# A gated linear attention: the decays' squares placed two units ahead, the old state added in PSUM, and fewer identity products

**Trace summary.** The page is one execution under the profiler, slowest core; times in us unless marked ns, Lnnn a source line. Parts: engine busy times, 40 slices in busy tenths (PEclk is TensorE's granted clock), DMA queues, the critical chain, the costliest instruction groups (busy, mean ns, idle before and its releaser), DMA issues. The chain is left out here.

```text
span 2569.3 us, 41296 instructions
## 1 busy us (share of the span) xinstructions
PE 2368.6 (92%) x14170; PEld 2237.0 (87%) x14171; DVE 1161.4 (45%) x2533; ACT 747.6 (29%) x1293; POOL 188.1 (7%) x176
## 2 busy tenths in 40 slices
PE   0398888999999999999999999999999999599998
PEld 0266666789999999999999999999999999488897
DVE  6787888554443333333333333333333322665543
ACT  4465666441112112111112111112112122344322
POOL 0000000000101101101101001011011000022221
PEclk9888889889999999999999999999999999699999
DMA  3012121110000000000000000000000011434210
GB/s 125 24 44 88 31 87 42 46 37 25 25 0 25 25 0 24 24 0 24 3 21 24 0 24 24 0 24 24 0 24 25 0 44 38 143 117 133 80 38 21
DMA packets 44717, 96.81 MB, mean 38 GB/s; under 512 B 4101, under 2 KB 26651, under 8 KB 44640
## 3 DMA queue, kind: packets, MB, share of 16 engines
q1 hardware_dynamic: 40672, 84.97, 9.7%
q0 software_dynamic: 3968, 10.82, 1.3%
HBM read 161.83 MB, written 10.81 MB: 67 GB/s over the span
## 5 line engine op out<-in xcount | busy, mean ns | idle before, releaser
L991 PE MATMUL bank<-x_parts,w_hi 128*128 (+1 forms) x3072 | 783.7, 336 | 0.1
L876 ACT ACTIVATE h_hi<-bank 128x384 fp32r<-128x384 f32 x512 | 250.2, 492 | 1250.6 <-PE bank L991 1250.5
L991 PEld LDWEIGHTS bank<-x_parts,w_hi 128*128 128x128 f32 x3072 | 554.5, 188 | 0.2 <-DVEq L913 0.2
L945 DVE SCALAR_TENSOR_TENSOR h_lo<-bank,h_hi 128x384 fp32r<-128x384 f32 x512 | 284.1, 557 | 577.4 <-ACT h_hi L876 577.4
L991 PE MATMUL bank<-x_parts,w_lo 128*128 (+1 forms) x1536 | 514.0, 335 | 0.0
L1003 PE MATMUL bank<-w_hi,h_hi 128*128 128x384 f32 x1536 | 513.3, 334 | 0.0
L1003 PE MATMUL bank<-w_hi,h_lo 128*128 128x384 f32 x1536 | 513.1, 334 | 0.0
L1003 PE MATMUL bank<-w_lo,h_hi 128*128 128x384 f32 x1536 | 513.0, 334 | 0.0
L965 DVE SCALAR_TENSOR_TENSOR mixed<-bank,gate,mixed 128x384 f32 (+1 forms) x336 | 207.7, 618 | 442.5 <-PE bank L1003 442.5
L991 PEld LDWEIGHTS bank<-x_parts,w_lo 128*128 128x128 f32 x1536 | 289.1, 188 | 0.0
L1003 PEld LDWEIGHTS bank<-w_lo,h_hi 128*128 128x128 f32 x1536 | 288.3, 188 | 0.0
(11 more groups left out here) (199 smaller groups left out, 2071.3 us busy)
## 6 DMA issues: line engine op xcount, KB each, us to landing
routed_w_raw<-in_moe_w SPq DMA_DIRECT2D x64, 1536.0 KB, 6.8
w_raw<-in_moe_w SPq DMA_DIRECT2D x32, 768.0 KB, 6.0
q_k<-in_qk SPq DMA_DIRECT2D x24, 512.0 KB, 3.6
decay<-in_a SPq DMA_DIRECT2D x20, 528.0 KB, 5.0
v_rows<-in_v SPq DMA_DIRECT2D x24, 192.0 KB, 2.4
mixed_rows<-mixed SPq DMA_DIRECT2D x4, 1152.0 KB, 4.6
decay<-in_a SPq DMA_DIRECT2D x4, 432.0 KB, 4.2
routed_x<-mixed_rows,gather_now POOLq DMA_INDIRECT x31, 3.1
```

The costliest lines, as they stand in the source:

```text
L876: nc.scalar.activation(h_parts[par][0][:, c, :], h_bank[c], ACT.Relu).then_inc(h_hi, 1)
L945: nc.vector.scalar_tensor_tensor(out=h_parts[par][1][:, c, :], in0=h_bank[c], scalar=0.0, in1=h_parts[par][0][:, c, :].bitcast(F32), op0=A ...
L991: last = nc.tensor.matmul(h_bank[c].rearrange("p (u s) -> p u s", u=SUB), w1_parts[half][w][:, k, c * PT:(c + 1) * PT], mem.x[:, bass.ds(b ...
```

**Old kernel.**

- median time of 3 runs: 2570.36 us
- span of the profiled execution: 2569.3 us
- PE busy: 2368.6 us (92%)
- PE weight loads busy (beside PE): 2237.0 us (87%)
- DVE busy: 1161.4 us (45%)
- ACT busy: 747.6 us (29%)
- the 96 products of `sum_squares` (L628): 75.0 us busy, 926 ns each
- idle time of PE before them: 128.6 us, ended mostly by ACT squares (L523)

**Reference program.**

```python
def _attn_ref(q, k, v, a_re, a_im):
    mag = np.sqrt(a_re * a_re + a_im * a_im)
    scale = np.minimum(mag, 0.999) / (mag + 1e-06)
    a_re_n, a_im_n = (a_re * scale, a_im * scale)
    for t in range(S):
        ar, ai = (a_re_n[:, :, t, :, None], a_im_n[:, :, t, :, None])
        new_re = ar * S_re - ai * S_im
        new_im = ar * S_im + ai * S_re
        kv = np.einsum('bhd,bhe->bhde', k[:, :, t], v[:, :, t])
        S_re, S_im = (new_re + kv, new_im)
        y[:, :, t] = np.einsum('bhd,bhde->bhe', q[:, :, t], S_re)
    return y

x = attn_out.transpose(0, 2, 1, 3).reshape(B * S, H * D)
x = _moe_ref(x)      # 8 experts, dense, balanced gate
return _moe2_ref(x)  # 8 experts, each row to one of them
```

**Patch.**

- `place_decays`, `squares` and `sum_squares` of unit u + 2 come earlier on ScalarE, and at the end of unit u instead of the middle of unit u + 1 on TensorE, save where unit u + 2 opens a batch. `guess_inverse` of unit u + 1 moves ahead of the copies of the keys, save where unit u + 1 opens a batch.
- ScalarE squares the raw decays (`square`) one unit earlier, VectorE adds them (`add_squares_of_a`) earlier in its list.
- `add_state` and its tile are gone from VectorE. TensorE adds the old state to the bank of key and value products by one product with the identity, and the others accumulate onto it.
- `keep_warm`, four products with the identity in each of the units 0 to 17 whose result nobody reads, becomes two, and only in units 4, 10 and 16.

```diff
--- before.py
+++ after.py
@@ -130,7 +130,6 @@
     sc = mem.at("scores", [PT, H, CH], F32, mem.after)
     state = mem.at("state", [PT, 2, 2, PAIRS, D], F32, mem.after)
     wide = mem.at("wide_state", [PT, 2, PAIRS, 2, D], F32, mem.after)
-    ssum = mem.at("state_sum", [PT, 2, PAIRS, D], F32, mem.after)
     st1 = mem.at("state_by_re", [PT, 2, PAIRS, D], F32, mem.after)
     st2 = mem.at("state_by_im", [PT, 2, PAIRS, D], F32, mem.after)
     yrow = mem.at("y_rows", [PT, DM], F32, mem.after)
@@ -149,6 +148,7 @@
 
     kept = lambda u: u - u // NCH
     passes_on = lambda u: u % NCH < NCH - 1
+    opens_batch = lambda u: u % NCH == 0
     span = lambda p: slice(p % NCH * STEPS, min(p % NCH * STEPS + STEPS, MID))
     hi_of = lambda u: mem.x[:, u, 0, :, :]
     lo_of = lambda u: mem.x[:, u, 1, :, :]
@@ -165,8 +165,8 @@
         pre_part, pre_placed, sq_ready, summed, log_ready, guess_ready, inverted, div_ready, scaled = map(
             sem, ("unit_decay_part", "unit_decay_placed", "squares_ready", "sum_of_squares_done", "log_ready", "guess_ready",
                   "inverted", "div_ready", "scaled"))
-        k_back, k_rows, scored, masked, kv_done, state_read, state_steps, state_ready, wide_ready = map(
-            sem, ("k_back", "k_rows_placed", "scored", "masked", "kv_done", "state_sum_read", "state_steps", "state_ready",
+        k_back, k_rows, scored, masked, kv_done, state_steps, state_ready, wide_ready = map(
+            sem, ("k_back", "k_rows_placed", "scored", "masked", "kv_done", "state_steps", "state_ready",
                   "wide_state_ready"))
         y_done, y_copied, x_back, xhi_placed, xlo_placed = map(
             sem, ("y_done", "y_copied", "x_transposed", "xhi_placed", "xlo_placed"))
@@ -342,27 +342,14 @@
                     in1=causal[:, :].unsqueeze(1).to_broadcast([PT, 4, CH]),
                     op0=ALU.min, op1=ALU.mult).then_inc(masked, 1)
 
-            def add_state(u):
-                if passes_on(u):
-                    dve.wait_ge(kv_done, kept(u) + 1)
-                    if u % NCH:
-                        dve.wait_ge(state_ready, kept(u))
-                        nc.vector.tensor_tensor(ssum[:, :, :, :], state[:, u % 2, :, :, :], kv, ALU.add).then_inc(
-                            state_read, 1)
-
             def decay_state(u, t):
                 if passes_on(u):
                     b, c = divmod(u, NCH)
-                    source = kv
-                    if c:
-                        source = ssum[:, :, :, :]
-                        dve.wait_ge(state_read, kept(u) + 1)
+                    if t == RE:
+                        dve.wait_ge(kv_done, kept(u) + 1)
                     across = W[:, b % 2, t, c * PAIRS:(c + 1) * PAIRS].unsqueeze(1).unsqueeze(3).to_broadcast([PT, 2, PAIRS, D])
                     dst = (st1, st2)[t]
-                    nc.vector.tensor_tensor(dst[:, :, :, :], source, across, ALU.mult).then_inc(state_steps, 1)
-                    if t == IM and not c:
-                        dve.wait_ge(state_steps, 2 * kept(u) + 2)
-                        dve.sem_inc(state_read, 1)
+                    nc.vector.tensor_tensor(dst[:, :, :, :], kv, across, ALU.mult).then_inc(state_steps, 1)
 
             def new_state(u):
                 if passes_on(u):
@@ -432,13 +419,13 @@
                 a, p = u + 1, u + NCH + 1
                 product(p, 0)
                 sums(p, 0)
+                if p + 1 < UNITS:
+                    add_squares_of_a(p + 1)
                 product(p, 1)
                 mask(u, 0)
                 sums(p, 1)
                 mask(u, 1)
                 product(p, 2)
-                if p + 1 < UNITS:
-                    add_squares_of_a(p + 1)
                 sums(p, 2)
                 product(p, 3)
                 sums(p, 3)
@@ -448,7 +435,6 @@
                 sums(p, 4)
                 divide(a)
                 product(p, 5)
-                add_state(u)
                 sums(p, 5)
                 scale(a, LEFT)
                 scale(a, RIGHT)
@@ -550,6 +536,7 @@
                 squares(u)
             guess_inverse(0)
             magnitude(NCH + 1)
+            square(NCH + 2)
 
             for u in range(UNITS):
                 p = u + NCH + 2
@@ -559,21 +546,24 @@
                         act.wait_ge(y_done, u)
                     nc.scalar.activation(krow[:, part, :, :], pairs(bank), ACT.Copy).then_inc(k_rows, 1)
 
+                if u + 1 < UNITS and not opens_batch(u + 1):
+                    guess_inverse(u + 1)
+                if u + 2 < UNITS and not opens_batch(u + 2):
+                    place_decays(u + 2)
                 if passes_on(u):
                     place_k_rows(RE, kt_re)
-                if u + 1 < UNITS:
+                    place_k_rows(IM, kt_im)
+                if u + 1 < UNITS and opens_batch(u + 1):
                     guess_inverse(u + 1)
-                if passes_on(u):
-                    place_k_rows(IM, kt_im)
                 if u >= 2:
                     place_logits(u - 2)
+                if u + 2 < UNITS and not opens_batch(u + 2):
+                    squares(u + 2)
                 if p < UNITS:
-                    square(p)
+                    magnitude(p)
                 if u:
                     act.wait_ge(x_back, u)
                     nc.scalar.activation(hi_of(u - 1), xt, ACT.Copy).then_inc(xhi_placed, 1)
-                if p < UNITS:
-                    magnitude(p)
                 if u + 2 >= UNITS:
                     n = u + 2 - UNITS
                     act.wait_ge(weights_in, 32)
@@ -590,9 +580,11 @@
                         own = slice(hh * ROW, (hh + 1) * ROW)
                         copied = nc.scalar.activation(wide[own, :, :, hh, :], state[own, 1 - u % 2, :, :, :], ACT.Copy)
                     copied.then_inc(wide_ready, 1)
-                if u + 2 < UNITS:
+                if u + 2 < UNITS and opens_batch(u + 2):
                     place_decays(u + 2)
                     squares(u + 2)
+                if p + 1 < UNITS:
+                    square(p + 1)
             act.wait_ge(x_back, UNITS)
             nc.scalar.activation(hi_of(UNITS - 1), xt, ACT.Copy).then_inc(xhi_placed, 1)
             place_logits(UNITS - 2)
@@ -646,7 +638,7 @@
 
                 def add_to_state(part, h):
                     return nc.tensor.matmul(kv[own(h), part, h // 2, :], krow[:, part, h // 2, own(h)], vn[:, u % 3, h, :],
-                                            start=True, stop=True)
+                                            start=c == 0, stop=c == 0 or (part == IM and h >= H - 2))
 
                 def turn_k(part, bank):
                     if kept(u):
@@ -666,7 +658,7 @@
                 for h in range(1, H, 2):
                     last = score(h)
                 last.then_inc(scored, 1)
-                if u + 1 < UNITS:
+                if u + 1 < UNITS and (u == 0 or opens_batch(u + 1)):
                     sum_squares(u + 1)
                 if passes_on(u):
                     turn_k(IM, kt_im)
@@ -676,7 +668,11 @@
                 pe.wait_ge(v_landed[u % 3], 16 * (u // 3 + 1))
                 if passes_on(u):
                     if kept(u):
-                        pe.wait_ge(state_read, kept(u))
+                        pe.wait_ge(state_steps, 2 * kept(u))
+                    if c:
+                        pe.wait_ge(state_ready, kept(u))
+                        nc.tensor.matmul(kvb[:, 0:2 * PAIRS * D], ident[:, :],
+                                         state[:, par, :, :, :].rearrange("p c g e -> p (c g e)"), start=True, stop=False)
                     for part in (RE, IM):
                         pe.wait_ge(k_rows, 2 * kept(u) + 1 + part)
                         for h in range(H):
@@ -700,8 +696,10 @@
                         last = nc.tensor.matmul(yb[:, h * D:(h + 1) * D], sc[:, h, :], vn[:, u % 3, h, :],
                                                 start=c == 0, stop=c == 0 or h % 2 == 1)
                 last.then_inc(y_done, 1)
-                if u + NCH < UNITS:
-                    for n in range(4):
+                if u + 2 < UNITS and not opens_batch(u + 2):
+                    sum_squares(u + 2)
+                elif u + NCH < UNITS:
+                    for n in range(2):
                         keep_warm(sc_a)
             turn_x(UNITS - 1)
             logits(UNITS - 2)
```

**Effect.** The kernel now needs 2.2% less time.

The changed kernel took 2512.2 us (median of 4 runs, 2507.33 to 2522.14) against 2570.78 us before (4 runs, 2568.89 to 2573.25). The ratio is 0.9776, with a 95% interval of 0.9753 to 0.98: a gain of 58 us, where 38 had been forecast. The profiled execution is the slowest of the four, 2522.14 us, so the trace shows 49 of these 58 us.

What follows compares the result with a forecast made beforehand. No engine was taken as full; a ring of waits set units of about 20 us. 40 us from 13 units, plus 0 to 5, less 3, summed to about 40 us: 2532 us predicted, 8 in 10 between 2512 and 2560.

Steps and rivals of the forecast that it cites:

- Three waits set the period: Units 0 to 16: waits of 35.0 us (TensorE, decays' squares), 45.4 us (VectorE, raw squares), 24.3 us (VectorE, guess) form a ring.
- The list is 16.5 to 17 us: VectorE's own work left per scan unit once the waits go, against 20.4 us: a gain of about 3 us.
- It counts in 13 of 17 units: Units around a batch's opening keep the old order; the gain in the other 13 or so comes to 40 us.
- a deduction for the keys' copies: 3 us taken off: the copies stand behind guess and decays on ScalarE and open a short gap on TensorE.
- The seven units without a scan gain 0 to 5 us: Units bound by TensorE: its wait for squares falls, against one more identity product; nearly nothing to 5 us gained.
- The added product of 384 columns: One more identity product per unit on TensorE, estimated at about 0.8 us.
- The state sum leaves VectorE for 0.55 us a unit: In VectorE's list: 0.55 us of state sum taken off some 17 us of work per unit.
- The strongest way to the other side: TensorE at half clock in most units: 14 us of work pass 21 us, about 2590 us; chance of any slowdown 0.10.
- the critical ring: Units 0 to 16: the ring of waits among TensorE, VectorE and ScalarE, said to set the period of about 20 us.

**Why the prediction was right, and where its sum was off.**

The direction and the main mechanism were right; the gain was 58 us (2570.8 to 2512.2 us, ratio 0.9776 with 0.9753 to 0.98) where 38 were forecast, just inside the low end of the range (2512 us). **The main cause is that VectorE no longer waits, once per unit, for ScalarE to square the raw decays.** That wait came to 45.4 us before and to 3.4 us after. With that part of the change alone (these squares one unit earlier on ScalarE with the magnitude ahead of the x copy, their sum earlier on VectorE) the kernel took 2530.0 us against 2571.0, 41 of the 58 us, and its steady units took 17.8 to 17.9 us instead of 20.3 to 20.7. The changed kernel with only that part undone took 2532.9 us, 21 us more than the full change. The two figures differ because the unit squares and the guess of the inverse, placed earlier, clear the same wait in the middle of a batch (units of 17.4 to 17.5 us), though not around an opening; which of the pieces moved does it was not run apart.

Point by point ("scan stretch" is the time of 16 units, from the first y copy to the seventeenth, in which VectorE also scans decays; a unit opens a batch when it is the first of its six):

- *Three waits set the period (TensorE's for the unit squares, VectorE's for the raw squares, and VectorE's for the guess of the inverse); all are taken off, and VectorE's own list is left.* Right in what is left: in a unit of the changed kernel VectorE was busy 17.16 of 17.50 us. But the three were not three gains in these units. The guess held VectorE up for only 0.4 us while the scan ran before the change; 23.8 of its 24.3 us lay in the seven units behind. And TensorE's wait for the unit squares fell from 29.9 to 12.3 us in the scan stretch with the raw squares early alone, and needed no more to give the steady units 17.8 us.
- *The list is 16.5 to 17 us, so a unit gains about 3 us.* The list was sized too short: its own rows, 17.67 us busy less 0.55, give 17.1, and the steady units take 17.5. The gain of 3 us held in these units all the same (20.3 to 20.7 down to 17.5).
- *It counts in 13 of 17 units, as those around an opening keep the old order.* The step that failed. The exception in the code is for the unit squares and the guess; the raw squares come early in every unit. The unit that opened the second batch went from 23.3 to 17.7 us. Other units gained nothing instead, one of them (22.4 us, before 20.7) mostly at half clock. Twelve of the 16 distances shrank, by 2.0 to 5.6 us and 39 us in all, and the other four grew by 0.8 us in sum. So 40 us (37 after a deduction for the keys' copies) against 38.5 measured in the trace is in part luck: nearly the right number of units, but not the units named.
- *The seven units without a scan gain 0 to 5 us.* Mis-sized: 101.1 to 93.9 us, 7.2 us in the trace. The added product of 384 columns, put at 0.8 us, comes to 0.7 from the row that it was estimated from (3.67 us for four of 512), and it took 0.89 us at full clock in this stretch. More is there to gain: in the changed kernel with the raw squares late, whose list is the same in this stretch, TensorE had its full clock throughout (1.00 against 0.91), and the stretch took 86.5 us.
- *No other gain is counted.* Missing from the forecast: 2.7 us before the first y copy (128.7 to 126.0). And the trace is of the slowest execution, 10 us above the median, so it shows 49 of the 58 us. In the changed kernel with the state added on VectorE, profiled at its median of 2509.5 us, the scan stretch took 281.6 us and the seven units 90.3, which is 44.0 and 10.8 us less than before.
- *The state sum leaves VectorE for 0.55 us a unit.* True in the unit and void in the total. With the sum back on VectorE a steady unit took 17.9 instead of 17.5 us, yet the kernel took 2509.5 us (2508.4 to 2510.6), no slower than the change.
- *The strongest way to the other side: without the identity products TensorE falls to half clock and becomes the limit.* It was real. Taken away alone from the kernel before, the products cost 29 us (2600.3 us, ratio 1.0111 with 1.0094 to 1.0128), as the clock over the scan stretch fell from 0.88 to 0.69. In the changed kernel the clock fell as well, to 0.80, but in a steady unit TensorE has slack: its 15 us of busy time stand against VectorE's 17.5. Two units at 0.50 took 18.3 and 18.7 us, and in the one behind the second of them (0.59) TensorE was busy 22.40 of 22.40 us, and the unit took 22.4 instead of 17.5. Putting the products back into the changed kernel raised the clock to 0.96 and left the total within the spread (2519.7 us, 2509.6 to 2524.2). The scan stretch stayed as long (286.3 against 287.1 us), since the 6 us won at the slow pair of units stood against 4.7 us lost around an opening.

What the unit squares' early sum is worth follows from these. With the unit squares, their sum and the guess back at their old places in the changed kernel it took 2550.3 us, 38 us more. With the products kept, the same late pieces cost some 10 to 18 us (2530.0 against 2519.7 for the changed kernel with its products back, and against 2512.2). So the early sum seems to be what makes the missing products bearable.

The Trainium skill, page "TensorE: Matmul & The Clock Gate", section Terms, prices throttled time at its length times the missing part of the clock. From the means of the rows, half-clock time in the scan stretch was 0.40 of 287.1, 115 us, in the changed kernel and 0.08 of 286.3, 23 us, with the products back, so by that rule some 46 us (an estimate) would lie between them. The runs differ by 0.9 us in that stretch: the rule prices TensorE's own work, and here it was not the limit in most units. The measurement decides.

What stays open: the changed kernel's executions spread over 15 us, and the one profiled is the slowest, with the lowest mean clock of the four (0.957 against 0.962 to 0.964). In it one unit at half clock cost 4.9 us (22.4 against 17.5) and the last stretch 7.4 us (93.9 against 86.5 at full clock), so the place of the half-clock spells may be most of that spread; no faster execution of it was profiled. The same page, section "What's actually happening", notes that the moment at which the clock changes varies from run to run with one kernel. No run here shows the moment itself, but the mean clock did vary: 0.927 to 0.939 over six executions of the kernel before without its products, the slower the lower (2616.0 us at 0.927, 2599.2 to 2600.6 at 0.938 and 0.939).

**What to carry to other kernels.**

In a list that an engine works through in order, look for the one wait per round on the engine that is otherwise nearly full, and make that input a round earlier. Another engine's wait in the same ring may then stop mattering (here TensorE's fell from 29.9 to 12.3 us by itself), and the gain ends where the engine's own list is the period (here 17.2 us busy of 17.5). Take the waits by stretch before adding them up: one total of 24.3 us lay almost wholly in other units. Filler products that keep TensorE's clock up could be dropped here only once TensorE was off the critical ring: nearly the same removal cost 29 us with the old order and nothing measurable with the new one. When an exception in the code spares some rounds, check for each moved piece whether it is spared too.

**What the runs showed of the hardware.**

- The fillers (the identity products that nobody reads) matter more than their own 3.67 us per unit suggest. Without most of them, and nothing else changed, TensorE's granted clock over the scan stretch fell from 0.88 to 0.69: from 0.24 of 325.6 us, 78 us, at 1.2 GHz to 0.62 of 352.2 us, 218 us. The second trace is of the slowest of six executions; the median was 16 us shorter.
- In that kernel TensorE also stood still longer, 54.2 us of the scan stretch instead of 36.5, and 48.7 us of it were spent waiting for the scaled rows (5.5 before).
- Executions of one kernel differed in their mean clock over the whole program and in their time together: 2599.2 to 2600.6 us at 0.938 and 0.939, 2611.5 and 2616.0 at 0.930 and 0.927; in the changed kernel with the fillers back, 2509.6 and 2511.5 us at 0.982, 2519.7 to 2524.2 at 0.974 to 0.977.
- Removing a wait on another engine raised the clock: with the raw squares early alone, TensorE's list unchanged, it went from 0.88 to 0.93 over the scan stretch.
- Half clock need not cost time: in the changed kernel with the state added on VectorE three units ran at 0.50 to 0.51, TensorE busy throughout, in 17.5 to 17.8 us, as long as their neighbours.
